# First state increments inside the first dense tile, half-width first weights, another order before layer 1

### Which function is being tuned?

```python
def _attn_ref(r, k, v, w, u):                  # r, k, v: (4, 8, 768, 48); w, u: (8, 48)
    B, H, S, D = r.shape
    state = np.zeros((B, H, D, D), dtype=np.float32)
    y = np.zeros_like(r)
    for t in range(S):
        kt, vt, rt = (k[:, :, t], v[:, :, t], r[:, :, t])
        cur = np.einsum('bhd,bhe->bhde', u[None] * kt, vt)
        y[:, :, t] = np.einsum('bhd,bhde->bhe', rt, state + cur)
        state = w[None, :, :, None] * state + np.einsum('bhd,bhe->bhde', kt, vt)
    return y

def reference(...):
    attn_out = _attn_ref(r, k, v, w, u)
    x = attn_out.transpose(0, 2, 1, 3).reshape(B * S, H * D)        # (3072, 384)
    x = ((x @ w_a) * (x @ w_b)) @ w_out                             # layer 1, width 1536
    h = x @ w_in                                                    # layer 2, width 2048
    return (h * np.clip(h + 3.0, 0.0, 6.0) / 6.0) @ w_out2          # (3072, 384)
```

### What does the change do?

The first weights of layer 1 (`w_a`, `w_b`, columns 0 to 511) come in twelve pieces of 256 columns in place of six of 512; layer 1 starts after the first six, and there are 6 staging buffers in place of 3. The four first `increment`s move from before layer 1 to slot 2 of its first tile, their state copies on DVE to slots 2 and 3. `w_up` is split into three tensors, so that the buffers of the first chunks lie over the second and third only. The first chunks' matmuls, ACT's copies and GpSimd's tables stand in another order; the four turned r/k tiles are loaded before the first v. `keep_warm` adds 4 and 6 matmuls on a zeroed tile around the last outputs. The zeroing of `state` and ACT's first activation stand ahead of the branch. ACT cuts two more pieces before layer 1, and two pieces a slot are taken in slots 0 to 6.

```diff
 PIECE = 512
-STAGES = 3
+STAGES = 6
+NARROW = 256
 LAG = 2
...
 
-        w_up = sb("w_up", [P, 2, 2, KC, F1], F32R, align=ALIGN)
+        w_up = [sb("w_up0", [P, 2, 2, KC, PIECE], F32R, align=ALIGN)]
         with ExitStack() as prologue:
...
             first_rk = sb("first_rk", [P, B, 2, NP, CH], of=prologue, align=ALIGN)
+            prod = sb("prod", [P, 2, NP, CH], of=prologue)
+        w_up += [sb("w_up1", [P, 2, 2, KC, PIECE], F32R, align=ALIGN)]
+        with ExitStack() as prologue:
+            first_v = sb("first_v", [P, B, H * D + H * EM], of=prologue, align=ALIGN)
             first_k = sb("first_k", [P, B, H * D], of=prologue)
-            first_v = sb("first_v", [P, B, H * D + H * EM], of=prologue)
-            prod = sb("prod", [P, 2, NP, CH], of=prologue)
+        w_up += [sb("w_up2", [P, 2, 2, KC, PIECE], F32R, align=ALIGN)]
         w_down = sb("w_down", [P, 2, N1, DM], F32R, align=ALIGN)
...
         three = sb("three", [P, 1])
+        first_use = sb("first_use", [P, 1])
         flag = sb("flag", [1, 1], I32)
...
         s_row, s_guard, s_flag = sem("w_row_loaded"), sem("guard_chain"), sem("flag_ready")
-        s_u, s_causal, s_ident, s_w_col = sem("u_loaded"), sem("causal_loaded"), sem("ident_loaded"), sem("w_col_loaded")
+        s_u, s_u_all = sem("u_loaded"), sem("u_for_all_loaded")
+        s_causal, s_ident, s_w_col = sem("causal_loaded"), sem("ident_loaded"), sem("w_col_loaded")
         s_frk, s_fk, s_fv = ([sem(f"first_{x}_loaded{q}") for q in range(B)] for x in ("rk", "k", "v"))
...
 
-        def in1_piece(g, q):
+        def in1_piece(col, wide, q):
             m, c = divmod(q, KC)
-            cols = slice(g * PIECE, (g + 1) * PIECE)
-            return (w_a, w_b)[m][c * P:(c + 1) * P, cols], lambda z: w_up[:, z, m, c, cols]
+            g, lo = divmod(col, PIECE)
+            return ((w_a, w_b)[m][c * P:(c + 1) * P, col:col + wide],
+                    lambda z: w_up[g][:, z, m, c, lo:lo + wide])
 
...
                 g, place = divmod(n, PLACES)
-                return w_up[:, z, place // KC, place % KC, g * PIECE:g * PIECE + DM]
+                return w_up[g][:, z, place // KC, place % KC, 0:DM]
             return w_down[:, z, n - PLACES * (GROUPS - 1), :]
...
             m, q = divmod(blk - FIRST, PB)
-            lo = (GROUPS - 1) * PIECE + q * P
-            return w_up[:, z, m, c, lo:lo + blocks * P]
+            return w_up[GROUPS - 1][:, z, m, c, q * P:(q + blocks) * P]
 
...
         pieces, ready_up1, ready_down1, ready_up2, ready_down2 = [], {}, {}, {}, {}
-        downs = ((0, 2), (2, 6), (6, N1))
-        for g in range(GROUPS):
-            pieces += [in1_piece(g, q) for q in range(PLACES)]
-            ready_up1[g * PB] = len(pieces)
-            for n in range(*downs[g]):
+
+        for col, wide, first_n, last_n in ((0, NARROW, 0, 0), (NARROW, NARROW, 0, 2), (PIECE, PIECE, 2, 6),
+                                           (2 * PIECE, PIECE, 6, N1)):
+            pieces += [in1_piece(col, wide, q) for q in range(PLACES)]
+            ready_up1[col // P] = len(pieces)
+            for n in range(first_n, last_n):
                 pieces += [wo1_piece(n)]
...
 
+        def pieces_at(slot):
+
+            if slot < 7:
+                return range(EARLY + 2 * slot, EARLY + 2 * slot + 2)
+            return range(slot + EARLY + 7, min(slot + EARLY + 8, LAYER1))
+
...
             sp.dma_start(u_col[0:W2], u_pairs).then_inc(s_u, 16)
+            load_first_rk(sp, 1)
             sp.dma_start(id_sb[:], ident).then_inc(s_ident, 16)
-            load_first_rk(sp, 1)
+            load_first_rk(sp, 2)
             sp.dma_start(causal_sb[:], causal).then_inc(s_causal, 16)
+            load_first_rk(sp, 3)
             load_first_v(sp, 0)
-            load_first_rk(sp, 2)
 
...
             eng.wait_ge(s_ident, 16)
-            for q in range(3):
+            for q in range(B):
                 eng.wait_ge(s_frk[q], 16)
...
             load_piece(sp, 0)
+            load_piece(sp, 1)
             load_first_v(sp, 1)
-            load_first_rk(sp, 3)
-            load_piece(sp, 1)
+            load_piece(sp, 2)
+            load_piece(sp, 3)
             load_first_v(sp, 2)
-            load_piece(sp, 2)
+            load_piece(sp, 4)
+            load_piece(sp, 5)
             load_first_v(sp, 3)
-            load_first_k(sp, 0)
-            load_first_k(sp, 1)
-            load_piece(sp, 3)
-            load_first_k(sp, 2)
-            load_first_k(sp, 3)
-            load_piece(sp, 4)
-            sp.dma_start(u_all[:], u.unsqueeze(0).to_broadcast([P, H, D])).then_inc(s_u, 16)
+            for q in range(B):
+                load_first_k(sp, q)
+            sp.dma_start(u_all[:], u.unsqueeze(0).to_broadcast([P, H, D])).then_inc(s_u_all, 16)
             load_natural(sp, B)
-            load_piece(sp, 5)
             load_rk(sp, B)
+            for m in range(EARLY, EARLY + STAGES):
+                load_piece(sp, m)
             load_natural(sp, B + 1)
             load_rk(sp, B + 1)
-            load_piece(sp, EARLY)
             for t in range(TILES - 1):
                 for slot in range(3 * N1):
-                    if t == 0 and EARLY + 1 + slot < LAYER1:
-                        load_piece(sp, EARLY + 1 + slot)
+                    for m in pieces_at(slot) if t == 0 else ():
+                        if m + STAGES < LAYER1:
+                            load_piece(sp, m + STAGES)
                     if (q := chunk_of(t, slot, 3)) is not None:
...
             first_loads_done(sp)
+            sp.wait_ge(s_zero, 1)
             general["sync"](sp)
...
             pool.wait_ge(s_rk, q - B + 1)
-            pool.wait_ge(s_u, 32)
+            pool.wait_ge(s_u_all, 16)
             nc.gpsimd.tensor_tensor(out=r_nat(q), in0=r_nat(q), in1=u_all[:], op=ALU.mult).then_inc(s_rku, 1)
...
         def pool_fast(pool):
-            first_product(pool, 0)
-            first_product(pool, 1)
+            for q in range(B):
+                first_product(pool, q)
+            cut_low(pool, 0)
+            cut_low(pool, 1)
             pool.wait_ge(s_powers, 1)
             table(nc.gpsimd, tab_sT[0:W2], coarse_s[0:W2, :, ::-1], fine[0:W2, :, FINE - 1::-1]).then_inc(s_tab_sT, 1)
-            first_product(pool, 2)
-            first_product(pool, 3)
-            nc.gpsimd.memset(state[:], 0.0).then_inc(s_zero, 1)
-            for m in range(EARLY):
+            for m in range(2, EARLY):
                 cut_low(pool, m)
...
                 for slot in range(3 * N1):
-                    if t == 0 and EARLY + slot < LAYER1:
-                        cut_low(pool, EARLY + slot)
+                    for m in pieces_at(slot) if t == 0 else ():
+                        cut_low(pool, m)
                     if (q := chunk_of(t, slot, 0)) is not None and q + 1 < CHUNKS:
...
         def beside_pe(pe, t, slot):
+            if t == 0 and slot == 2:
+                for q in range(B):
+                    increment(pe, q)
             if (q := chunk_of(t, slot, 0)) is not None:
...
                 pe.wait_ge(s_g, n)
-            cols = slice(i * P, (i + 1) * P)
+            cols = slice(i % PB * P, (i % PB + 1) * P)
             for c in range(KC):
                 for z, (a, b) in enumerate(PRODUCTS):
-                    mm = pe.matmul(up_ps[:, m, :], w_up[:, a, m, c, cols], x_cut[:, t % 2, b, c, :],
+                    mm = pe.matmul(up_ps[:, m, :], w_up[i // PB][:, a, m, c, cols], x_cut[:, t % 2, b, c, :],
                                    start=(c == 0 and z == 0), stop=(c == KC - 1 and z == 2))
...
 
+        def keep_warm(pe, times):
+
+            for _ in range(times):
+                pe.matmul(acc_ps[:, 1, 0:CH], idle[:, 0:P], idle[:, 0:CH], start=True, stop=True)
+
...
             weights(pe, 0)
+            weights(pe, 1)
+            own_of_first(pe, 2)
             pe.wait_ge(s_ident, 16)
...
             mm.then_inc(s_tab_ps, 1)
-            own_of_first(pe, 2)
-            weights(pe, 1)
-            own_of_first(pe, 3)
             outputs(pe, 0)
             weights(pe, 2)
+            own_of_first(pe, 3)
             pe.wait_ge(s_tab, NP)
...
             outputs(pe, 2)
+            keep_warm(pe, 4)
             outputs(pe, 3)
-            for q in range(B):
-                increment(pe, q)
+            keep_warm(pe, 6)
             tensor_layer1(pe, True)
...
         def beside_act(act, t, slot):
-            if t == 0 and EARLY + slot < LAYER1:
-                cut_high(act, EARLY + slot)
+            for m in pieces_at(slot) if t == 0 else ():
+                if m == FIRST_OF_G2:
+                    act.wait_ge(s_delta, B)
+                if m >= EARLY + BEFORE:
+                    cut_high(act, m)
             if t == 0 and slot in (2, 3):
...
         LATE = 30
+        BEFORE = 2
+        FIRST_OF_G2 = ready_up1[2 * PB] - PLACES
 
...
             cut_high(act, 1)
+            own_and_diagonal(2)
+            x_high(act, 0, True)
```

(27 more changed lines are left out.)

### Where does the old version spend its time?

The page is one execution under the profiler, slowest core; times in us unless marked ns, Lnnn a source line. Parts: engine busy times, 40 slices in busy tenths (PEclk is TensorE's granted clock), DMA queues, the critical chain, the costliest instruction groups (busy, mean ns, idle before and its releaser), DMA issues.

```text
span 954.8 us, 13312 instructions
## 1 busy us (share of the span) xinstructions
PE 937.3 (98%) x5510; PEld 766.0 (80%) x5510; DVE 368.9 (39%) x584; ACT 329.6 (35%) x645; POOL 185.2 (19%) x158
## 2 busy tenths in 40 slices
PE   8799999999999999999999999999999999999997
PEld 6578888888888888877888888888888888888885
DVE  6364524442443444334222334334343343343332
ACT  3355332332233232322322233333343333333332
POOL 6566411111121020000155592000000000000000
PEclk7799999999999999999999999999999999999999
DMA  7544221130121121212031230100100100100001
GB/s 212 165 127 157 67 83 50 51 100 34 56 95 58 49 77 51 83 50 84 1 124 50 58 103 30 34 34 1 34 33 1 67 1 1 67 0 1 34 1 36
DMA packets 23461, 56.31 MB, mean 59 GB/s; under 512 B 2401, under 2 KB 6882, under 8 KB 23394
## 3 DMA queue, kind: packets, MB, share of 16 engines
q1 hardware_dynamic: 18994, 46.74, 15.7%
q10 hardware_dynamic: 4400, 8.65, 2.4%
HBM read 45.95 MB, written 9.44 MB: 58 GB/s over the span
## 4 chain that ended last, share of the span: by engine, by line
PE 96%; DVE 1%; POOL 1%; ACT 0%; issue 0%; DMA 0%; DVEq 0%; POOLq 0%; ACTq 0%
PE up_ps L587 31%; PE up_ps L657 21%; PE acc_ps L601 16%; PE acc_ps L671 10%; PE att_ps L671 10%; PE att_ps L505 2%; PE att_ps L545 1%; PE att_ps L558 1%; PE att_ps L563 1%; PE att_ps L553 1%; PE att_ps L531 1%; POOL first_k L442 0%; PE up_ps L505 0%; PE acc_ps L517 0%; POOL w_up L236 0%
## 5 line engine op out<-in xcount | busy, mean ns | idle before, releaser
L587 PE MATMUL up_ps<-x_cut,w_up 128*128 128x512 f32 x1296 | 311.6, 394 | 0.3 <-DVE tmp L956 0.3
L587 PEld LDWEIGHTS up_ps<-x_cut,w_up 128*128 128x128 f32 x1296 | 242.3, 189 | 55.2 <-issue 3.0
L769 ACT ACTIVATE g_cut<-tmp 128x512 fp32r<-128x512 f32 x168 | 106.4, 633 | 216.7 <-DVE tmp L956 144.0
L964 DVE SCALAR_TENSOR_TENSOR g_cut<-tmp,g_cut 128x512 fp32r<-128x512 f32 x168 | 125.8, 749 | 117.5 <-ACT g_cut L769 117.5
L601 PE MATMUL acc_ps<-g_cut,w_down 128*128 128x512 f32 x648 | 158.0, 391 | 0.0
L601 PEld LDWEIGHTS acc_ps<-g_cut,w_down 128*128 128x128 f32 x648 | 120.9, 188 | 26.4 <-issue 1.0
L958 DVE SCALAR_TENSOR_TENSOR tmp<-tmp,up_ps 128x512 f32<-128x512 f32 x96 | 66.1, 689 | 182.8 <-ACT tmp L763 182.8
L763 ACT ACTIVATE tmp<-up_ps,three 128x512 f32<-128x512 f32 x96 | 66.3, 691 | 170.9 <-PE up_ps L657 170.9
L956 DVE TENSOR_TENSOR tmp<-tmp,up_ps 128x512 f32<-128x512 f32 x72 | 49.6, 688 | 189.9 <-PE up_ps L587 186.2
L657 PE MATMUL up_ps<-x_cut,w_up 128*128 128x512 f32 x432 | 105.7, 389 | 0.0
L657 PE MATMUL up_ps<-x_cut,w_in_first 128*128 128x512 f32 x432 | 105.4, 389 | 0.0
(11 more groups left out here) (91 smaller groups left out, 576.5 us busy)
## 6 DMA issues: line engine op xcount, KB each, us to landing
nat<-in_natural SPq DMA_DIRECT2D x20, 704.0 KB, 5.2
rkT<-in_rk_turned SPq DMA_DIRECT2D x20, 448.0 KB, 4.0
w_raw<-in_moe_w_out SPq DMA_DIRECT2D x28, 192.0 KB, 2.3
layer_out_T<-stage ACTq DMA_DIRECT2D x6, 768.0 KB, 3.3
x_cut<-layer_out_T SPq DMA_DIRECT2D x6, 768.0 KB, 4.3
outT<-stage ACTq DMA_DIRECT2D x5, 768.0 KB, 3.3
w_raw<-in_moe_w_in SPq DMA_DIRECT2D x12, 256.0 KB, 3.2
w_raw<-in_moe_w_a SPq DMA_DIRECT2D x9, 256.0 KB, 4.0
```

The lines of the kernel that those rows point to most:

```text
L587: mm = pe.matmul(up_ps[:, m, :], w_up[:, a, m, c, cols], x_cut[:, t % 2, b, c, :], start=(c == 0 and z == 0), stop=(c == KC - 1 and z == 2))
L769: nc.scalar.activation(g_cut[:, n % GR, HI, :], tmp[:, n % 2, :], ACT.Copy, scale=1.0 if n < TILES * N1 else 1.0 / 6.0).then_inc(s_gh, 1)
L964: dve.scalar_tensor_tensor(out=lo, in0=tmp[:, n % 2, :], scalar=1.0 if n < TILES * N1 else 1.0 / 6.0, in1=hi.bitcast(F32), op0=ALU.mult, o ...
```

### How long did it take before?

| | before |
|---|---|
| median of 3 runs | 958.34 us (957.08 to 959.92) |
| profiled execution: its own time | 956.61 us |
| profiled execution: span | 954.8 us |
| PE busy | 937.3 us (98%) |
| DVE / ACT / POOL busy | 368.9 / 329.6 / 185.2 us |
| share of PE in the chain that ended last | 96% |
| mean granted clock of PE | 0.986 |

### What was expected?

TensorE is almost gapless once the dense part begins, so its start and contents set the time. Terms: -5.9 + 2.0 - 1.9 - 0.3 + 0.5 = -5.6 us; 0.3 allowed for waits gives -5.3, so 953.0 us (950.4 to 956.6).

### What happened to the run time?

The edit saved 0.52% of the run time.

| | before | after |
|---|---|---|
| median (5 runs each) | 958.34 us (957.08 to 959.92) | 953.15 us (953.10 to 953.75) |
| profiled execution / its span | 956.61 / 954.8 us | 953.62 / 951.8 us |
| first dense matmul (chain of waits) | 39.48 us | 36.13 us |
| last store begins | 947.11 us | 943.36 us |

The ratio is 0.9948, with a 95% interval of 0.9933 to 0.9962: about 5.2 us faster. In a second comparison it was 0.9961 (0.9940 to 0.9983), with medians of 957.46 and 953.40 us: 4.1 us, the changed kernel where it was and the kernel before 0.9 us faster. The two profiled executions lie only 2.99 us apart: that of before was 1.73 us under its median, that of after 0.47 us over its own. The table of the profiles therefore explains 3.75 us up to the last store, not the whole 5.19 us.

What follows compares the result with a forecast made beforehand.

Steps and rivals of the forecast that it cites:

- The earlier start: Start of the dense part: without GpSimd's key scaling and the increments ahead of it, up to 5.9 us sooner.
- the reordered prologue: Early part ahead of layer 1: outputs 0 about 2 us sooner, outputs 1 later; counted as nothing, 1 us either way.
- The copy: Table's copy behind chunk 2's diagonals (2.45 us): outputs 1 comes about 2 us later after outputs 0.
- The increments inside: First dense tile: the 64 increment matmuls, now within the dense stream, add an estimated 2.0 us at full clock.
- The clock: First dense matmuls: they ran at half clock for roughly 4 us; warming matmuls may make the start warm, gaining 1.9 us.
- The stall of 0.3 us: Second feature block: its product stood behind the state copies on DVE and cost TensorE 0.3 us, which goes.

### Why the prediction came out right, and which of its steps did not

The forecast was 953.0 us (950.4 to 956.6), the measurement 953.15. The direction and the mechanism were right; the near-exact number is partly luck. The two profiled executions differ by only 2.99 us, a second pair by 2.73, and a second comparison of medians gave 4.1 us, against a forecast of 5.3.

**The main cause.** Before, TensorE waited 3.4 us for GpSimd's scaled keys, then did the four increments, and began the dense part at 39.48 us, although its input was ready near 33.5 us. It was busy for only 1.6 us between 28 and 34 us, the granted clock fell from 1.00 to 0.50 near 33.4 us, and the dense part began at half clock. With the increments inside the first dense tile and warming matmuls in the last waits it begins at 36.13 us in the first profile (36.58 in a second one), at full clock. Putting the increments back in front costs 2.49 us, removing the warming matmuls 2.39 us, and making the first weight pieces wide again 1.58 us; the order ahead of layer 1 put back costs 0.56 us, no more than the spread of its runs. The parts overlap: they add up to 7.0 us, the whole change measured 5.2.

Of the 3.35 us by which the dense part begins sooner, moving the increments gave about half. With them put back they take 1.68 us ahead of it, and no wait for the keys is left: GpSimd begins to scale them at 33.28 us instead of 34.69, and TensorE is through with the last outputs and the warming matmuls only at 36.13 us. The start would then be near 37.8 us (an estimate: 36.13 + 1.68), which is still 1.7 us sooner than before.

**The earlier start: right in kind, too large.** It was put at up to 5.9 us, by the kernel before's input being ready near 33.5 us. The profiles show 3.35 us. The input became ready 2.3 us later, at 35.74 us, and the last warming matmuls held the start 0.39 us more. The step that failed was taking the reordered prologue as neutral. It assumed that outputs 0, the attention outputs of the first chunk, would come 2 us sooner and offset the copy of GpSimd's table, which now stands behind ScalarE's diagonals. The copy cost what was forecast: outputs 1 came 2.2 us later, at 26.64 instead of 24.44 us, and the input with them. But outputs 0 came no sooner, at 20.63 instead of 20.56 us. TensorE's blocks ahead of them had become 1.12 us shorter, and VectorE's first scaled chunk came 1.19 us later, since a comparison of the guard, the four scans and one table product had each run beside an operation of GpSimd and lost 0.42, 1.04 and 0.47 us. The loss of the scans is chance in part, as it hangs on when one load lands: over two profiles each, outputs 0 began at 20.56 and 21.71 us before and at 20.63 and 21.07 us after, 0.3 us sooner on average. With the old order ahead of layer 1 put back, outputs 0 came at 23.49 us, 2.9 us later than in the first profile of the kernel before, and VectorE's first scaled chunk alone was 2.6 us later.

The second thing that the forecast left out is that TensorE runs its small blocks at half clock (0.50, the level of 1.2 GHz) from about 12 to 31 us. With the table copied early but the clock low, outputs 1 came at 24.7 us, TensorE had no gap left, and the time was still 953.57 us; 2.01 us of that chain are the warming matmuls ahead of the last outputs, and a version without them was not run. With early warming matmuls alone the time was 952.09 us, and with both the dense part began at 32.18 us and the time was 950.99 us. So the low clock is a bound of the prologue beside VectorE's late chunk and the table's copy, and which of them ends last changes from one version to the next.

**The increments inside: 2.0 us were charged, 1.57 us measured**, and even that was covered. With them in front, TensorE waited 1.88 us for GpSimd's cuts of the second half of the first weights, at the place where the increments stand in the changed kernel. The forecast charged them in full.

**The clock: 1.9 us were counted, about 2.2 us found.** The first 18 dense matmuls took 6.29 us before, while 18 at full clock take 4.08. Taking the warming matmuls out made the first 27 take 7.97 us instead of 6.15. With warming added to the kernel before, the dense part shrank by 2.18 us, though the matmuls took back about 1.0 us of it on their way, and the time did not move clear of noise (957.34 us).

**The stall of 0.3 us** (TensorE waiting for the product behind the state copies) is gone from the list of waits, but gave nothing that can be found: beside 54 matmuls at full clock (12.24 us), the first stretch holds 15.04 - 12.24 - 2.21 = 0.59 us of other time before, and 14.43 - 12.24 - 1.57 = 0.62 after.

**The narrow pieces were given no price**, and are worth 1.6 us: with pieces of 512 columns, GpSimd's two cuts ahead of the table took 2.92 us, outputs 1 waited 2.3 us for the table's copy instead of 0.3, and the key products began 2.1 us later.

**The sum.** From the profiles: -3.35 for the start, -0.61 for the stretch to the first down product, +0.21 behind it, in all -3.75 us up to the last store. The forecast's terms gave -5.3. The medians differ by 5.19 us because the profiled execution of the kernel before was 1.73 us faster than its median and that of after 0.47 us slower, while the stretch behind the beginning of the last store was 0.75 us longer in the changed kernel: 3.75 - 0.75 + 1.73 + 0.47 = 5.2 us. The kernel before spreads over 953.1 to 960.0 us in all comparisons, the changed one over 952.4 to 954.2. That the warm start takes away a lottery (the clock rose after 1.2 us of dense work in one profile of the kernel before and after 4.1 us in another) fits. So do the executions without a profile: of those of the kernel before in the three later comparisons, 13 at a mean clock of 0.983 or 0.984 took 956.8 to 960.0 us, and 7 at 0.987 or more took 953.1 to 956.8 us. The lottery of the scans adds to it: in a second profile of the kernel before they took 1.06 us longer, and the dense part began 1.13 us later. But no profile near 958.3 us was caught, so where the median execution of before loses its last 1.7 us stays open.

### What carries over to other kernels?

Before moving work off the way to a long busy stretch, look at the granted clock in the stretch ahead: at half clock TensorE's own small blocks can be the bound that hides the worth of a reordering (16 small matmuls took 2.01 us at half clock and 1.09 at full). Filler matmuls in real gaps pay, 2.39 us here; where no gap was left, four of them stood in the chain with 2.01 us. Before moving GpSimd work forward, look at what VectorE does beside it: three early operations of VectorE lost 1.9 us in all that way, and outputs 0 came no sooner for a shorter TensorE chain. Work moved into a dense stretch is cheapest where the stretch would have waited for something else; here 1.57 us of increments stood on 1.88 us of waiting for weight cuts. Compare the profiled executions with the medians before matching a sum to either.

### What did the runs show of the hardware?

VectorE's scans with two SBUF inputs lost about 1.05 us for each GpSimd product that started before the last of them (1.37, 2.42 and 3.44 us for the same four scans), so the landing time of one load changes which engine is late. A comparison of 384 elements on VectorE took 0.77 us beside GpSimd's zeroing of a tile (1.38 us long), and 0.35 us without it.

The granted clock after the same kind of work rose at 43.6 us in one execution of the kernel before and at 41.8 us in another. With the table copied early, TensorE ran small matmuls without a gap from 16 to 34 us, all at 0.50. The executions of one kernel spread with the clock: the version with early warming, an early table and the outputs cut ahead of the diagonals ran from 947.20 us (mean clock 0.997) to 953.47 us (0.989).
